# One more attention round in TensorE's repeated body, no state update behind the last groups, and the first Fourier products beside the last y

## The edit

- TensorE's repeated body runs rounds 1 to 24; rounds 25 and 26 stay written out. Round 24 in the body also runs the unit `tokk` (four transposes) for a group 24 that doesn't exist; nobody reads its result.
- On every engine, the units that only serve the state (`upd_k`, `upd_b`, `xt`, and the transfer `vb`) leave out group 23.
- In `first_pieces` TensorE no longer waits for the last y at its start, but before its first product into bank 2.

```diff
--- before.py
+++ after.py
@@ -43,6 +43,7 @@
 EMPTY = {"m3": 1, "ut": 2, "du0": 1, "r": 2, "res1": 1, "du1": 1, "rv": 2, "cp": 2, "res2": 1, "ru": 2, "du2": 1, "vb": 2, "res3": 1, "u": 1, "xsd": 1}
 WARM = 36
 FIRST = 1
+STATE_ONLY = ("upd_k", "upd_b", "xt", "vb")
 EXTRA = {name: max(0, -ahead - FIRST) for name, ahead in ORDER_PE}
 FILLED = ("tokb", "tokk", "abk", "tokd", "nn0", "n2", "n2t", "m1", "n4", "n4t", "m2", "n8", "m3", "xsd", "rhs_a", "sol0", "sol1", "sol2",
           "sol3", "res1", "res2", "res3", "upd_k", "upd_b", "ut", "ru", "rv", "y_k", "y_b")
@@ -127,7 +128,7 @@
 
         for g in range(-max(EMPTY.values()), NG - min(a for _, a in order)):
             for name, ahead in order:
-                if 0 <= g + ahead < NG:
+                if 0 <= g + ahead < (NG - 1 if name in STATE_ONLY else NG):
                     run(name, g + ahead)
                 elif empty and g + ahead < 0 and g + ahead + EMPTY.get(name, 0) >= 0:
                     empty(name, g + ahead)
@@ -731,12 +732,12 @@
                 if g + ahead >= 0:
                     unit(name, g + ahead)
         pe.wait_ge(rest_cleared, REST_CLEARED)
-        with pe.Fori(FIRST, NG):
+        with pe.Fori(FIRST, NG + 1):
             for name, ahead in ORDER_PE:
                 unit(name)
-        for g in range(NG, NG - min(a for _, a in ORDER_PE)):
+        for g in range(NG + 1, NG - min(a for _, a in ORDER_PE)):
             for name, ahead in ORDER_PE:
-                if g + ahead < NG:
+                if g + ahead < (NG - 1 if name in STATE_ONLY else NG):
                     unit(name, g + ahead)
 
     return done["y"]
@@ -1248,7 +1249,6 @@
                     last.then_inc(filled, 1)
 
             def first_pieces():
-                pe.wait_ge(y_done, NG)
                 pe.wait_ge(early.tok_lo_done, HT)
                 pe.wait_ge(lo_done, N1)
                 pe.wait_ge(added, NA)
@@ -1256,6 +1256,8 @@
                     for n in range(3):
                         _, f, cnt, c = first_stage(n)
                         f0, m = KF[f]
+                        if n == 2:
+                            pe.wait_ge(y_done, NG)
                         for i in tiles:
                             x_hi, x_lo = fold_hi[:, 0, i, f0:f0 + m], fold_lo[:, 0, i, f0:f0 + m]
                             if n == 0 and i == tiles[0]:
```

## The computation

```python
def _attn_ref(r, k, v, w, a, b):          # (4, 8, 768, 40) each
    state = np.zeros((B, H, D, D))
    for t in range(S):
        y[:, :, t] = einsum('bhd,bhde->bhe', rt, state)
        Sa = einsum('bhde,bhe->bhd', state, at)
        state = state * wt[:, :, None, :] - einsum('bhd,bhe->bhde', Sa, bt) \
                + einsum('bhd,bhe->bhde', vt, kt)
    return y

def _moe_ref(x, w_ch1, w_ch2):            # x: (4, 768, 320)
    u = x + np.real(fft(fft(x, axis=1), axis=2))
    un = (u - mean(u)) / sqrt(var(u) + 1e-06)
    return u + np.maximum(un @ w_ch1, 0) @ w_ch2        # 1280 wide

def _moe2_ref(x, w_tok1, w_tok2, w_ch1, w_ch2):
    u = x + (np.maximum(x.T @ w_tok1, 0) @ w_tok2).T    # 256 wide, over the tokens
    return u + np.maximum(u @ w_ch1, 0) @ w_ch2         # 1536 wide
```

## Baseline

| | before |
|---|---|
| time, median of 3 runs | 995.66 us (990.18 to 1000.15) |
| profiled execution: own time / span | 994.72 / 992.6 us |
| TensorE busy | 953.8 us (96%) |
| VectorE, ScalarE, GpSimd busy | 499.6, 349.1, 300.6 us |
| mean granted TensorE clock | 0.989 |
| chain that ended last | PE 92%, issue 3%, POOL 3%, DVE 1% |

### Profiler output for the unedited kernel

One profiled execution on the slowest core, in us unless ns is written; L12 is line 12 of the kernel. 1 busy time (PEld: TensorE's weight loads), 2 busy tenths in 40 slices (PEclk: granted clock), 3 DMA queues, 4 the chain that ended last, 5 costly groups with the idle time before them and its releaser, 6 DMA issues.

```text
span 992.6 us, 48525 instructions
## 1 busy us (share of the span) xinstructions
PE 953.8 (96%) x21454; PEld 909.3 (92%) x21454; DVE 499.6 (50%) x941; ACT 349.1 (35%) x758; POOL 300.6 (30%) x361
## 2 busy tenths in 40 slices
PE   6899999999999769999999999999999999999998
PEld 3788888889888769899999999999999999999998
DVE  4367767667676348766433334444843233223322
ACT  3465656566656424333211112232332122112211
POOL 6365565565655336905200000025600000000000
PEclk9899999999999889999999999999999999999999
DMA  8266666667665336401200000001100000000000
GB/s 254 97 186 195 195 197 202 194 217 245 212 204 168 113 102 186 127 22 49 78 1 0 0 0 0 0 0 53 41 1 21 20 0 20 20 20 7 13 20 20
DMA packets 50518, 86.80 MB, mean 87 GB/s; under 512 B 6336, under 2 KB 30016, under 8 KB 50464
## 3 DMA queue, kind: packets, MB, share of 16 engines
q1 hardware_dynamic: 48848, 81.96, 26.3%
q0 software_dynamic: 880, 3.69, 1.2%
q10 hardware_dynamic: 736, 0.48, 0.2%
HBM read 70.37 MB, written 7.86 MB: 79 GB/s over the span
## 4 chain that ended last, share of the span: by engine, by line
PE 92%; issue 3%; POOL 3%; DVE 1%; DMA 0%; ACT 0%; POOLq 0%; SPq 0%; DVEq 0%; ACTq 0%
PE d_bank L1538 13%; PE d_bank L1552 13%; PE pp L476 12%; PE c_bank L1538 11%; PE c_bank L1552 11%; PE pr L476 9%; PE ps L476 4%; PE f_bank L1247 3%; PE f_bank L1217 3%; POOL at L259 3%; PE t_bank L1687 2%; PE t_bank L1674 2%; PE ps L672 2%; PE ps L532 1%; PE pr L498 1%
## 5 line engine op out<-in xcount | busy, mean ns | idle before, releaser
L1454 ACT ACTIVATE d_h_hi<-d_bank 128x384 fp32r<-128x384 f32 x96 | 47.1, 491 | 197.3 <-PE d_bank L1538 197.3
L1491 DVE SCALAR_TENSOR_TENSOR d_h_lo<-d_bank,d_h_hi 128x384 fp32r<-128x384 f32 x96 | 53.6, 558 | 75.2 <-ACT d_h_hi L1454 75.2
L1552 PE MATMUL d_bank<-w_lo,d_h_hi 128*128 128x320 f32 x288 | 89.1, 309 | 0.0
L1552 PE MATMUL d_bank<-w_hi,d_h_hi 128*128 128x320 f32 x288 | 89.1, 309 | 0.0
L1552 PE MATMUL d_bank<-w_hi,d_h_lo 128*128 128x320 f32 x288 | 89.1, 309 | 0.0
L1454 ACT ACTIVATE c_h_hi<-c_bank 128x384 fp32r<-128x384 f32 x80 | 37.4, 489 | 143.3 <-PE c_bank L1538 143.3
L1552 PE MATMUL c_bank<-w_hi,c_h_hi 128*128 128x320 f32 x240 | 74.9, 312 | 0.0
L1552 PE MATMUL c_bank<-w_hi,c_h_lo 128*128 128x320 f32 x240 | 74.3, 309 | 0.0
L1552 PE MATMUL c_bank<-w_lo,c_h_hi 128*128 128x320 f32 x240 | 74.2, 309 | 0.0
L1503 DVE TENSOR_TENSOR d_o<-d_bank,u_all 128x320 f32<-128x320 f32 x24 | 11.8, 492 | 111.0 <-PE d_bank L1552 111.0
L1491 DVE SCALAR_TENSOR_TENSOR c_h_lo<-c_bank,c_h_hi 128x384 fp32r<-128x384 f32 x80 | 42.2, 554 | 37.4 <-ACT c_h_hi L1454 37.4
(11 more groups left out here) (271 smaller groups left out, 2787.7 us busy)
## 6 DMA issues: line engine op xcount, KB each, us to landing
e_raw<-in_e SPq DMA_DIRECT2D x72, 256.0 KB, 4.3
r_raw<-in_c SPq DMA_DIRECT2D x24, 768.0 KB, 4.3
tok<-tok_of SPq DMA_DIRECT2D x24, 320.0 KB, 2.7
e_raw<-in_e SPq DMA_DIRECT2D x24, 260.5 KB, 4.0
va<-in_c SPq DMA_DIRECT2D x24, 160.0 KB, 2.5
vb<-in_c SPq DMA_DIRECT2D x24, 160.0 KB, 2.7
attention_out<-yout SPq DMA_DIRECT2D x92, 40.0 KB, 2.0
stage<-in_moe_w_ch POOLq DMA_DIRECT2D x4, 640.0 KB, 5.7
```

The source lines that it names most:

```text
L1454: nc.scalar.activation(h_hi[:, m, :], bank[m % 4][:, 0:TW], ACT.Relu).then_inc(h_hi_done, 1)
L1491: nc.vector.scalar_tensor_tensor(h_lo[:, m, :], bank[m % 4][:, 0:TW], 0.0, h_hi[:, m, :].bitcast(F32), ALU.max, ALU.subtract).then_inc(h_l ...
L1552: last = nc.tensor.matmul(bank[4 + t % 2][:, 0:E], lhs, rhs, start=(m == 0 and i == 0), stop=(m == NM - 1 and i == 2))
```

## Timing with the edit

The kernel now needs 0.76% less time.

The changed kernel takes 989.05 us (median of 19 runs, 986.27 to 991.72), beside 996.17 us for the kernel before (19 runs). The ratio is 0.9924, with a 95% interval of 0.9909 to 0.9938, so it is about 7.5 us faster. A second set of runs gave 0.9932 (0.9917 to 0.9947). The profiled execution took 988.15 us with a span of 985.7 us, against 994.72 and 992.6.

The account below looks back on a forecast made before the run. The prediction took TensorE to bound the kernel. Its terms, 6.9 + 2.1 = 9.0 us, with some tenths likely from the moved waits, gave 995.7 - 9.2 = 986.5 us, range 981 to 992.

Parts of the forecast that it names:

- The round in the body: First round written out behind TensorE's body: run in the body, it takes 13.2 instead of 20.1 us, gaining 6.9 us.
- One wait may go, perhaps 1 us: Two rounds still written out: fewer instructions lie ahead, so one wait for code may go, perhaps 1 us.
- Both leave TensorE's path: 2.07 us: Before the Fourier products: last state update and evacuation of y leave TensorE's path, gaining 2.07 us.
- The sum, 9.0 us: Whole kernel: 6.9 us from the round in the body plus 2.1 us before the Fourier products.

## Looking back

### Why the prediction was right in its size, and wrong in one of its terms

**The main cause.** The kernel is about 7.5 us faster (ratio 0.9924) because one round of the attention that TensorE ran as straight-line code now runs in the repeated body. Written out it took 20.1 us, in the body 13.1 us: 7.0 us. Of these, 4.9 us were three waits for code (1.34, 1.66 and 1.91 us); the other 2.1 us fall into a stretch in which the granted clock was down to 0.91 and then 0.67, and no run took the two apart. The rest of the end of the attention hardly moved: the two rounds that stay written out took 20.4 instead of 20.2 us, and from the last y product to the end of the first Fourier products it took 7.3 instead of 7.1 us.

**The round in the body: right, 6.9 us forecast, 7.0 seen.** The prediction took the round's time from a neighbour in the body, and read the waits that nothing in the profile released as fetching of code. That holds up. With one more round written out the kernel took 1006.95 us, 10.3 more than the kernel before, with 33 instead of 28 instruction transfers; that round took 21.5 us instead of 13.2, at full clock throughout. The transfers themselves show it. They are of 16 KB (0.46 MB over 28), and between two waits TensorE starts 125 to 127 matmuls by the profile's count, each with its weight load. In the kernel before such transfers landed at 333.7, 337.5, 341.8, 353.9 and 358.0 us, and the five waits for code in rounds 24 and 25 each ended about 1.5 us later. The Trainium skill, "Runtime: NRT & Kernel Launch", Instruction fetch mechanics, says the same of the blocks: 16 KiB, 256 instructions. It also calls the cost of crossing a border "mostly hidden"; here waits of up to 3.82 us stood on the chain, so the measurement decides. In the body 128 of these matmuls, of 40 to 128 columns, take 2.4 us (13.2 us for 704). In the round that was written out on top, a transfer of code began every 3.6 to 4.2 us. The code doesn't come in as fast as TensorE uses it up.

**"One wait may go, perhaps 1 us": wrong.** The two waits for code in round 25 came to 2.80 us before and 2.71 after, and no time was saved: the two written-out rounds took 20.2 and 20.4 us. The waits come with the code that is left straight, and where it begins only decides where they fall.

**"Both leave TensorE's path: 2.07 us": this is the step that failed.** The prediction counted the last state update and the wait for the last y as 2.07 us that the Fourier products would start, and end, sooner. They did begin 1.6 us sooner behind the last y product (0.44 us instead of 2.07). But they then took 6.90 instead of 5.05 us, because TensorE was still at half clock (granted 0.50, that is 1.2 GHz of 2.4) until about 367 us, after the waits for code and for a copy. In the kernel before the wait for y fell into the half-clock time, and the products began when the clock was back. So by the traces of the two kernels the term was worth about -0.2 us, not 2.1. Nor did VectorE leave the path. `first_pieces` also waits for a counter, `added`, that VectorE counts up behind its last y, and in the changed kernel this released the first product. With the state update left out alone, and the wait for y in place, the products began 0.6 us behind the last y product, so nearly all of the earlier start comes from the update. The runs agree: with only the wait for y moved the kernel took 994.96 against 995.8 us, and the changed kernel with this wait put back took 989.07 us beside its own 990.03 on the same chip. Six filler matmuls ahead of the last y products brought the Fourier products to 4.99 us, but held the y products back by 2.3 us. The Trainium skill, "TensorE: Matmul & The Clock Gate", Part 1, has it that activity releases the throttle; the trace agrees as far as it goes, since the clock fell behind gaps and came back during the products.

**A part that the prediction didn't see: the parts depend on each other.** The longer body alone gave 992.5 against 995.8 us, 2 to 3 us instead of 6.9. Leaving out the last state update alone gave nothing (995.54 against 995.8). Together they gave all. With the update put back into the changed kernel it took 993.31 us, 3.3 more than the changed kernel on the same chip. The trace with the longer body alone shows where these 3 us go, beside the changed kernel: 1.54 us are a wait for code, since a border of the code falls 9 matmuls before the end of the update; 1.3 us are the update's own matmuls at half clock; 0.6 us are a longer wait for VectorE behind them; and the products took 0.2 us less. Without the update the border falls into the Fourier products, which take 0.18 us each at full clock and 0.32 at half, and no wait was seen there.

**How much was luck.** In the prediction the last state update was a part of 2.07 us; with the longer body it was worth about 3 us, and the longer body without this removal brought not 6.9 but 2 to 3 us. The sum, 9.0 us, came near the measured 7.5 because these two misses nearly cancelled.

**Why the waits for code differ so much.** At nearly the same place in round 25 the wait was 1.16 us in one trace of the changed kernel, 2.72 us in another trace of the same kernel, and 3.00 us with the body alone. But it ended 11.3, 11.5 and 11.5 us behind the end of round 24. The transfer behind the shortest and that behind the longest took 0.9 us each and began at the same time, 351.2 us. So the code came when it came, and the wait is short where TensorE reaches the border late: in the trace with 1.16 us it had waited longer at the border before and then run at half clock. Half clock ahead of such a wait therefore cost little.

**What is left open.** What sets the time between two transfers of code wasn't settled; loads of data run at that time, but no run took them away. The split of the 3 us of the state units is read from one pair of traces, and no run separated its parts.

**A better version.** The state update of the group before the last serves nobody either. Without it the kernel took 984.92 us (0.9883). With twelve of the Fourier products also moved ahead of the last y products it took 983.48 us (0.9867, interval 0.9849 to 0.9885), faster than both kernels.

### What to carry to other kernels

When an engine issues short instructions back to back, code written out behind a loop has a price of its own: compare a round in the loop with the same round outside, from the same instruction to the same instruction, and look for waits that nothing releases. Judge the removal of a unit with the rest of the change in place, since it may also remove the place where a wait for code would fall. And before counting an earlier start as gain, read the granted clock at the new start: products that start 1.6 us sooner at half clock can end no sooner. Before moving a wait, look for a second one behind it on the same engine.

### What was not expected of the hardware

- A written-out round of about 700 short matmuls cost 7.0 to 8.3 us more than the same round in the body, and waits for code reached 3.82 us. In the kernel before each wait for code in rounds 24 and 25 ended about 1.5 us behind the landing of a 16 KB transfer.
- A stretch with less work in it can take as long or longer: from the last y product to the end of the first products it took 7.1 us with the state update and 7.3 without. The 27 Fourier products took 4.97 to 7.30 us, by how much of them fell into half clock.
- The transfers of instructions count the written-out code: 28 before, 33 with one more round written out, 22 with one less.
